# Attention with one group of full transposes a step, 64-row score tiles, and the probabilities scaled on GpSimd

### What does this kernel compute?

```python
# q, k, v: (4, 8, 576, 64): batch, heads, rows, head size; nine chunks of 64 rows
scores = scale * np.matmul(q_c, k_c.transpose(0, 1, 2, 4, 3))      # 64 x 64 for each chunk
scores = scores - np.max(scores, axis=-1, keepdims=True)
attn = np.exp(scores)
attn = attn / (np.sum(attn, axis=-1, keepdims=True) + 1e-09)
out = np.matmul(attn, v_c)
x = out.transpose(0, 2, 1, 3).reshape(B * S, H * D)                # 2304 x 512

h = x @ w_in                                                       # 512 x 2048
x = (h - np.tanh(h)) @ w_out
# then: gate, and for e in 0..7: out += P[:, e:e + 1] * (np.maximum(x @ w1[e], 0) @ w2[e])
```

### What does the change do?

Each step has one group of transposes on TensorE, `turn(s)`: four of q, four of k, one that takes the last 64 rows of q and of k together, and five of the probabilities of step s-3, all of them of 128 rows. Two copies on ScalarE take the whole group out of PSUM in place of five. The scores are 20 products a step, with 64 rows of contraction and 64 columns, one for each head of each tile, and kT's zeros are gone. The product with v is of step s-5 in iteration s, where it was of i-2. The multiplication with the inverse row sums is GpSimd's, in its own program order: scale of i-3, interleaving of q of i+1, loads of v of i-2. v lies in the memory of `dn_lo`, so five of the splits of the second weights come after the attention. The first loads of k are issued by ScalarE's queue. Five groups of `up` stand among the last iterations in place of three, and the steps are written out with no loop.

```diff
-            for i in range(STEPS + LAG):
-                if i == LAG:
+            pair_heads(0)
+            for i in range(STEPS + 3):
+                if i == 2:
...
-                if i < STEPS:
-                    pair_heads(i)
-                if i >= LAG:
-                    load_v(i - LAG)
+                if i >= 3:
+                    scale_probs(i - 3)
+                if i + 1 < STEPS:
+                    pair_heads(i + 1)
+                if 2 <= i < STEPS + 2:
+                    load_v(i - 2)
...
+            def scale_probs(i):
+                p3 = prob[i % 2].rearrange("p (c s) -> p c s", s=CH)
+                pool.wait_ge(row_sum, 3 * i + 3)
+                pool.tensor_tensor(p3, p3, rsum[i % 2].unsqueeze(2).to_broadcast([128, 2 * NPAIR, CH]),
+                                   ALU.mult).then_inc(prob_ready, 1)
+
             def load_v(i):
-
                 j, b, par = i // B, i % B, i % 2
-
                 wait(pool, attended, i - 1)
                 for h in range(2):
                     pool.dma_start(v_in[par][h * CH:(h + 1) * CH, :, h * HD:(h + 1) * HD],
...
+            def copy_turned(s):
+
+                part = slice(0 if s < STEPS else 2, 3 if s >= 3 else 2)
+                act.wait_ge(turned, s + 1)
+                nc.scalar.activation(turned_sb[s % 2][:, part, 0:FULL], T_ps[:, part, :], ACT.Copy).then_inc(copied, 1)
+                nc.scalar.activation(turned_sb[s % 2][:, part, FULL:S],
+                                     TAIL_ps[:, 0:3 * CH].rearrange("p (x s) -> p x s", x=3)[:, part, :],
+                                     ACT.Copy).then_inc(copied, 1)
...
-                nc.vector.reciprocal(rsum, rsum).then_inc(row_sum, 1)
-                dve.wait_ge(row_sum, 3 * i + 3)
-                nc.vector.tensor_tensor(p3, p3, per_row(rsum), ALU.mult).then_inc(prob_ready, 1)
+                nc.vector.reciprocal(rsum[i % 2], rsum[i % 2]).then_inc(row_sum, 1)
...
+            def turn(s):
+
+                last = None
+                wait(pe, copied, 2 * s)
+                if s < STEPS:
+                    pe.wait_ge(q_paired, s + 1)
+                    pe.wait_ge(k_loaded[s % 2], 64 * (s // 2 + 1))
+                    for c in range(RUN):
+                        nc.tensor.transpose(T_ps[:, 0, :].rearrange("p (t c) -> p c t", c=RUN)[:, c, :],
+                                            q_in[s % 2][:, c, :], ident)
+                    for c in range(RUN):
+                        nc.tensor.transpose(T_ps[:, 1, c * 128:(c + 1) * 128], k_in[s % 2][:, c, :], ident)
+                    last = nc.tensor.transpose(TAIL_ps[:, 0:128], tail_in[s % 2], ident)
+                if s >= 3:
+                    i = s - 3
+                    pe.wait_ge(prob_ready, i + 1)
+                    for c in range(NPAIR):
+                        dst = T_ps[:, 2, c * 128:(c + 1) * 128] if c < RUN else TAIL_ps[:, 128:256]
+                        last = nc.tensor.transpose(dst, prob[i % 2][:, c * 128:(c + 1) * 128], ident)
                 last.then_inc(turned, 1)
...
+            def score(i):
+                pe.wait_ge(copied, 2 * (i + 1))
                 wait(pe, shifted, i)
+                last = None
                 for n in range(2 * NPAIR):
-                    c = min(n, NCH - 1)
-                    last = nc.tensor.matmul(S_ps[64 * (n % 2):64 * (n % 2) + 64, (n // 2) * 128:(n // 2 + 1) * 128],
-                                            qT[u % 2][:, c * CH:(c + 1) * CH], kT[:, c * 128:(c + 1) * 128],
-                                            start=True, stop=True)
+                    c, half = min(n, NCH - 1), slice(64 * (n % 2), 64 * (n % 2) + 64)
+                    for h in range(2):
+                        rows = slice(h * HD, (h + 1) * HD)
+                        last = nc.tensor.matmul(S_ps[half, h, (n // 2) * CH:(n // 2 + 1) * CH],
+                                                turned_sb[i % 2][rows, 0, c * CH:(c + 1) * CH],
+                                                turned_sb[i % 2][rows, 1, c * CH:(c + 1) * CH], start=True, stop=True)
                 last.then_inc(scored, 1)
...
+            turn(0)
+            score(0)
+            turn(1)
+            for s in range(2, STEPS):
+                if s >= 5:
+                    attend(s - 5)
+                turn(s)
+                score(s - 1)
+            attend(STEPS - 5)
+            turn(STEPS)
+            score(STEPS - 1)
+            attend(STEPS - 4)
+            turn(STEPS + 1)
+            up(0, 0, fresh=True, groups=[0])
+            attend(STEPS - 3)
+            up(0, 0, fresh=True, groups=[1])
+            turn(STEPS + 2)
+            up(0, 0, fresh=True, groups=[2])
+            attend(STEPS - 2)
+            up(0, 0, fresh=True, groups=[3])
+            attend(STEPS - 1)
+            up(0, 0, fresh=True, groups=range(4, AHEAD))
...
+                        if s == 0:
+                            for j in range(AHEAD):
+                                weight_lo(0, KF + j)
```

More of the change, by code:

```diff
@@ L37, in build @@
     ROUNDS = 8
[L38 to L47, removed]
+    LASTB = STEPS - B
+    EARLY = {13: (0,), 14: (1,), 15: (2, 3)}
+    SPLIT = {14: (0,), 15: (1,), 16: (2, 3), 17: (4, 5), 18: (6, 7)}
+    AHEAD = 5
     NT = N // 128
@@ L127, in build @@
         q_runs = [raw[:, RING - 2 + b, :].rearrange("p (h r) -> p h r", h=2) for b in range(2)]
[L130 to L137, removed]
+        q_in = [carve(FULL).rearrange("p (c h) -> p c h", h=128) for _ in range(2)]
+        k_in = [carve(FULL).rearrange("p (c h) -> p c h", h=128) for _ in range(2)]
+        tail_in = [carve(128) for _ in range(2)]
+        turned_sb = [carve(3 * S).rearrange("p (x s) -> p x s", x=3) for _ in range(2)]
         prob = [carve(NPAIR * 128) for _ in range(2)]
-        probT = carve(S)
         rmax = carve(2 * NPAIR)
-        rsum = carve(2 * NPAIR)
+        rsum = [carve(2 * NPAIR) for _ in range(2)]
         ident = carve(128)
         wg_raw = carve(KD * E).rearrange("p (k e) -> p k e", k=KD)
-        T_ps, S_ps, O_ps = (ps[:, b * 512:b * 512 + n] for b, n in ((0, S), (2, NPAIR * 128), (6, S)))
-        PT_BANK = 4
+        v_at = nc.alloc_sbuf_tensor_at("v_at", [128, 2, NCH, 128], fp32, offset=dn_lo_at)
+        v_in = [v_at[:, x, :, :] for x in range(2)]
+        T_ps = ps[:, 0:3 * 512].rearrange("p (x s) -> p x s", x=3)
+        TAIL_ps = ps[:, 3 * 512:3 * 512 + 256]
+        S_BANK = 4
+        S_ps = ps[:, S_BANK * 512:(S_BANK + 2) * 512].rearrange("p (h x) -> p h x", h=2)[:, :, 0:NPAIR * CH]
+        O_ps = ps[:, 6 * 512:6 * 512 + S]
         def acc_of(pair):
@@ L226, in build @@
         turned = sem("turned")
[L227 removed]
+        copied = sem("copied")
         scored = sem("scored")
@@ L319, in wait, with up_bank @@
                 eng.wait_ge(semaphore, value)
[L321 to L336, removed]
+        def up_bank(g, f):
+            return 4 if g == 0 and f == 2 else f % UPB
         block = ctx.enter_context(nc.Block())
@@ L342, in _, with load_q @@
         def _(sp):
-            def load_q(j, b, i):
-                par = b % 2
+            def load_q(i):
+                j, b, par = i // B, i % B, i % 2
                 wait(sp, q_paired, i - 1)
@@ L349, in load_q, with load_k @@
                     sp.dma_start(q_runs[par][:, h, :],
-                                 q[b, ds(2 * j + h, 1), 0:FULL, :].rearrange("h (p c) d -> p (h c d)", c=RUN)
+                                 q[b, 2 * j + h, 0:FULL, :].rearrange("(p c) d -> p (c d)", c=RUN)
                                  ).then_inc(q_loaded[par], 16)
[L353 to L360, removed]
-                                 ).then_inc(k_loaded[par], 16)
[L362 to L373, removed]
+            def load_k(i):
+                j, b, par = i // B, i % B, i % 2
+                wait(sp, turned, i - 1)
+                for x, src in enumerate((q, k)):
+                    sp.dma_start(tail_in[par][x * CH:(x + 1) * CH, :].rearrange("p (h d) -> p h d", h=2),
+                                 src[b, 2 * j:2 * j + 2, FULL:S, :].rearrange("h p d -> p h d")
+                                 ).then_inc(k_loaded[par], 16)
+                if i:
+                    for h in range(2):
+                        sp.dma_start(k_in[par][:, :, h * HD:(h + 1) * HD],
+                                     k[b, 2 * j + h, 0:FULL, :].rearrange("(c p) d -> p c d", p=128)
+                                     ).then_inc(k_loaded[par], 16)
             def load_chunk(s, j, src):
@@ L415, in load_pair @@
                                      ).then_inc(row_loaded[row], 16)
[L417 to L422, removed]
-            chunks = 0
-            for b in range(B):
-                load_step(HP - 1, b, B * (HP - 1) + b)
-                for j in range(chunks, EARLY_CHUNKS[b]):
+            load_q(0)
+            chunks = 0
+            for i in range(STEPS):
+                load_k(i)
+                if i + 1 < STEPS:
+                    load_q(i + 1)
```

(203 more changed lines are left out.)

15 lines of the change are left out of this document (8 added, 7 removed).

### Where does the old version spend its time?

The page is one execution under the profiler, slowest core; times in us unless marked ns, Lnnn a source line. Parts: engine busy times, 40 slices in busy tenths (PEclk is TensorE's granted clock), DMA queues, the critical chain, the costliest instruction groups (busy, mean ns, idle before and its releaser), DMA issues.

```text
span 2021.8 us, 30820 instructions
## 1 busy us (share of the span) xinstructions
PE 1994.6 (99%) x11031; PEld 1828.4 (90%) x11031; DVE 1106.0 (55%) x1767; ACT 781.4 (39%) x1481; POOL 545.9 (27%) x732
## 2 busy tenths in 40 slices
PE   7999999999999999999999999999999999999999
PEld 5799999999888999888999889998899998899988
DVE  5853334446875665545655556555456554555553
ACT  5732223234523444333443334443334433344432
POOL 3300000000433233333233333333323333333330
PEclk9999999999999999999999999999999999999999
DMA  5620001033212222112532122221252221122211
GB/s 146 167 74 1 1 22 53 2 108 120 84 48 68 73 73 73 62 58 66 192 94 73 52 68 77 73 72 54 63 200 84 74 68 57 62 73 73 73 62 42
DMA packets 97009, 150.89 MB, mean 75 GB/s; under 512 B 32688, under 2 KB 52656, under 8 KB 96944
## 3 DMA queue, kind: packets, MB, share of 16 engines
q1 hardware_dynamic: 78000, 94.94, 15.3%
q0 software_dynamic: 18944, 55.07, 8.6%
HBM read 134.23 MB, written 15.73 MB: 74 GB/s over the span
## 4 chain that ended last, share of the span: by engine, by line
PE 93%; DVE 2%; ACT 2%; DMA 1%; issue 1%; POOL 1%; SPq 0%; POOLq 0%; DVEq 0%; ACTq 0%
PE ps L1603 12%; PE ps L1601 12%; PE ps L1599 12%; PE ps L1538 11%; PE ps L1540 11%; PE ps L1539 11%; PE ps L1417 7%; PE ps L1419 7%; PE ps L1418 7%; DMA up_raw<-in_moe_w 1%; PE ps L1360 1%; ACT acc L568 1%; PE ps L1339 1%; PE ps L1350 1%; PE ps L1372 1%
## 5 line engine op out<-in xcount | busy, mean ns | idle before, releaser
L1603 PE MATMUL ps<-dn_hi,h_lo 128*128 128x512 f32 x1152 | 449.5, 390 | 0.0
L1601 PE MATMUL ps<-dn_lo,h_hi 128*128 128x512 f32 x1152 | 449.4, 390 | 0.0
L1599 PE MATMUL ps<-dn_hi,h_hi 128*128 128x512 f32 x1152 | 448.6, 389 | 0.0
L510 POOL DMA_DIRECT2D up_raw<-in_moe_w x288 | 209.0, 730 | 683.2 <-DVE up_lo L1042 235.3
L1538 PE MATMUL ps<-X_hi,up_hi 128*128 128x384 f32 x768 | 258.5, 337 | 2.7 <-ACT sum_a L742 1.4
L1540 PE MATMUL ps<-X_hi,up_lo 128*128 128x384 f32 x768 | 257.8, 336 | 0.0
L1539 PE MATMUL ps<-X_lo,up_hi 128*128 128x384 f32 x768 | 257.4, 335 | 0.0
L1603 PEld LDWEIGHTS ps<-dn_hi,h_lo 128*128 128x128 f32 x1152 | 216.2, 188 | 45.2
L1601 PEld LDWEIGHTS ps<-dn_lo,h_hi 128*128 128x128 f32 x1152 | 216.2, 188 | 43.2
L1599 PEld LDWEIGHTS ps<-dn_hi,h_hi 128*128 128x128 f32 x1152 | 216.3, 188 | 42.9
L1116 DVE SCALAR_TENSOR_TENSOR acc<-ps,P,acc 128x512 f32<-128x512 f32 x126 | 94.6, 751 | 278.6 <-PE ps L1603 278.6
(11 more groups left out here) (152 smaller groups left out, 3534.6 us busy)
## 6 DMA issues: line engine op xcount, KB each, us to landing
dn_raw<-in_moe_w SPq DMA_DIRECT2D x192, 256.0 KB, 2.6
up_raw<-in_moe_w POOLq DMA_DIRECT2D x96, 256.0 KB, 3.2
up_raw<-in_moe_w POOLq DMA_DIRECT2D x192, 128.0 KB, 2.9
xs<-X_hi SPq DMA_DIRECT2D x28, 192.0 KB, 2.4
xs<-X_lo SPq DMA_DIRECT2D x28, 192.0 KB, 2.6
acc<-in_v POOLq DMA_DIRECT2D x32, 144.0 KB, 3.4
X_hi<-xs SPq DMA_DIRECT2D x6, 768.0 KB, 4.2
X_lo<-xs SPq DMA_DIRECT2D x6, 768.0 KB, 5.7
```

Of the source, the lines that this page charges most:

```text
L510: pool.dma_start(up_raw[:, at * 256:at * 256 + width].rearrange("p (k f) -> p k f", f=128), w1_v[ds(e, 1), :, kt, f * 128:(f + 1) * 128].r ...
L1599: nc.tensor.matmul(dst, hh[:, f, cols], dn_hi[:, f, :], start=f == 0, stop=False, skip_group_check=True)
L1601: nc.tensor.matmul(dst, hh[:, f, cols], dn_lo[:, f, :], start=False, stop=False, skip_group_check=True)
L1603: last = nc.tensor.matmul(dst, hl[:, f, cols], dn_hi[:, f, :], start=False, stop=f == KF - 1, skip_group_check=True)
```

### How fast was the old version?

| What | Value |
|---|---|
| median of three runs | 2020.53 us |
| profiled execution, its own time | 2023.52 us |
| span of its trace | 2021.8 us |
| busy in the span | PE 99%, DVE 55%, ACT 39%, POOL 27% |
| granted TensorE clock, mean | 0.998 |
| 0 to 20 us | PE busy 11.14 us, POOL 6.50 us |
| 20 to 40 us | PE busy 18.09 us, DVE 13.79, ACT 11.64, POOL 4.78 |
| 60 to 80 us | PE busy 18.99 us, DVE 16.81, ACT 15.58, POOL 8.32 |
| 90 to 100 us | PE busy 9.08 us |
| 100 to 110 us | PE busy 6.88 us, granted clock 0.89 |
| 120 to 140 us | PE busy 20.00 us |
| last product with v ends | 112.0 us (in the chain, 110.46 + 1.56) |

### What was predicted before the run?

A 7.0 us cycle through GpSimd was to replace TensorE's 5.1 us slot: 21 us lost over eleven iterations, about 3 in the last three, 1 to 2 by late splits, some 5 given back; about +20 us, 2040 us (2020 to 2055).

### Faster or slower?

The kernel now needs 1.3% more time.

| What | Before | After |
|---|---|---|
| median | 2021.1 us (4 runs) | 2046.37 us (4 runs, 2044.11 to 2048.54) |
| profiled execution, its own time | 2023.52 us | 2044.11 us |
| span of its trace | 2021.8 us | 2042.4 us |
| mean granted TensorE clock | 0.998 | 0.991 |

The changed kernel is slower: the ratio is 1.0128, with a 95% interval of 1.0113 to 1.0144. The forecast was 2040 us (2020 to 2055).

A forecast was written before the change was run, and what follows sets the result against it.

The forecast's parts named there:

- TensorE bound the attention before, with 0.21 us of waiting in a slot of 5.1 us: Steady attention before the change: TensorE sets the 5.1 us slot, and only 0.21 us of it is a wait.
- The change leaves TensorE about the same work, 5.0 us a step: TensorE after the change: transposes about 2.3 us, scores about 1.4, product with v 1.3, so 5.0 us a step.
- The new order closes a cycle through GpSimd: Attention step: v's loads wait for an earlier product with v, scaling follows them on GpSimd, the last five transposes await it.
- The cycle takes 7.0 us: Attention period: scores 1.4, product with v 1.3, loads 1.5, scaling 1.8, five transposes 0.8, hand-overs 0.2; 7.0 us against 5.1.
- Eleven iterations lose 21 us: Attention iterations 5 to 15: the period of 7.0 us against 5.1 costs 21 us in all.
- The late splits of the second weights may add 1 to 2 us: Second weights (w_out): splitting part of them late may add 1 to 2 us.
- The last three iterations cost about 3 us more: Last three iterations: same GpSimd cycle, about 3 us more after the `up` groups have filled part of it.
- Start and seam give 5 us back: Earlier start, and TensorE's 3.1 us of idle time between 100 and 110 us, give back some 5 us together.
- The way to the other side, a scaling of 0.8 us and loads that fit beside it: Attention: step is TensorE's 4.9 us, start and seam gain on top, about 2013 us; chance of faster 0.1.

### Why the prediction came out right, and what in it was wrong

The main cause of the measured loss is a cycle through GpSimd's program order. The loads of v of a step wait for the product with v of two steps earlier, the scaling of the same step stands behind these loads in program order, and the last five transposes of the next group wait for the scaling. It holds TensorE idle for about 2 us in each step, which makes a step 5.86 us at full clock where it was 5.1. With nothing but the scaling moved ahead of the loads the kernel took 2016.81 us, 0.9975 of the kernel before, where the changed kernel took 1.0128 of it. Of the 1.5% between them, about 30 us, the waits are one part and the lower clock that came with them is the other. The dense layer's second product, with w_out, started 30.3 us earlier with that line moved (106.4 us against 136.7); 12.2 us of these also go when the wait is only filled with work, and are the clock's, and the other 18.1 us are left for the waits.

Against the kernel before, the profiled execution of the changed kernel is 20.6 us longer: 14.2 us up to the start of that second product (12.2 of them gone with the wait filled, so that 2.0 are what the cycle costs beyond what the rest of the change gives back), 5.1 us from there to the experts, by the late splits of the second weights, and 1.3 us in the experts.

Step by step:

- *TensorE bound the attention before, with 0.21 us of waiting in a slot of 5.1 us.* This held.
- *The change leaves TensorE about the same work, 5.0 us a step.* This failed. It was left with 3.84 us: 0.74 for the scores, where 1.4 were taken, 1.9 for the fourteen transposes, where 2.3 were, and 1.2 for the product with v. What the cycle took was therefore in part given back: with the cycle open, steps were 4.57 us.
- *The new order closes a cycle through GpSimd.* This held, in the order forecast: product with v, two load issues, scaling, five transposes. The scaling ends TensorE's wait 15 times, for 29.4 us together.
- *The cycle takes 7.0 us.* This step failed. It is 0.77 us (five transposes) + 0.74 (scores) + 1.22 (product with v) + 1.50 (load issues) + 1.27 (scaling) + about 0.35 (hand-overs) = 5.86 us. The load issues, the five transposes and the product with v were right. The scores were taken at 1.4 us, at the rate of the product with v, and took 0.74. The Trainium skill ("TensorEngine Tiling (Array Packing)", Overview, The Solution, and Tiling Modes, Key Properties) says that the array can be made into four independent tiles of 64 by 64, and that different tiles can work in parallel. The trace agrees, without isolating it: a product of 64 columns took 18.5 ns from start to start in tiles of 64 by 64 (the scores, 40 in 0.74 us) and 34 ns in tiles of 128 by 64 (the product with v, 36 in 1.22 us). The scaling was taken at 1.8 us, in proportion to 0.75 us for 256 columns, and took 1.27 us for 640: from these two numbers, and if both are the same kind of work, I estimate the part that grows at 1.35 ns a column and the fixed part at 0.4 us, so a rate read from a short instruction was too high.
- *Eleven iterations lose 21 us.* They lost about 16: the ten steps between the transposes of the first and the last of these iterations took 6.5 us on average, not 7.0. At 5.86 against 5.1 us the cycle alone would lose about 8 us there; the rest is in the five steps that took 6.7 to 7.4 us. With TensorE kept busy by useless transposes, and so at full clock, all steps took 5.86 us and the kernel was 13 us faster than the changed one, 2033.05 us; the product with w_out then starts only 2.0 us later than in the kernel before. So the cycle without its effect on the clock is nearly paid back by the rest of the change.
- *What the forecast left out: TensorE's clock.* With 2 us of idle time in each step the engine fell to 1.2 GHz again and again. The granted clock was 0.83 from 60 to 110 us, the same 40 score instructions took 0.74 us in one step and 1.27 in the next, with a granted clock of 1.00 in 69.30 to 75.00 us and 0.50 in 75.90 to 79.30, and steps took up to 7.4 us. Filling the wait took 12.2 us off the way to the product with w_out. The Trainium skill ("TensorE: Matmul & The Clock Gate", Part 1: The HAM clock gate) names two states of the clock, of which the throttled one is the default that activity releases; the two granted values of the trace, 0.50 and 1.00, agree with two states.
- *The late splits of the second weights may add 1 to 2 us.* They added 5.1 us. With v in another place and the splits as early as before this was gone: the way from the start of the product with w_out to the experts was 393.7 us as before, where the changed kernel needs 398.8, and the kernel took 2039.76 us.
- *The last three iterations cost about 3 us more.* What they cost alone was not separated. The way to the product with w_out grew by 14.2 us and the eleven iterations by about 16, so start, first iterations and last three together gave 1 to 2 us back. TensorE's waits for the scaling in the last three were 3.65, 3.26 and 0.94 us, and the granted clock was 0.74 in 100 to 120 us.
- *Start and seam give 5 us back.* This failed in its parts. The start gave 0.4 us, the first transposes being at 5.40 us where they were at 5.80. The 3.1 us of idle time between 100 and 110 us were not given back: in 100 to 120 us TensorE was busy for 13.08 of 20 us, where it had been for 16.89.
- *The way to the other side, a scaling of 0.8 us and loads that fit beside it.* With the scaling back on VectorE (0.82 us) the kernel took 2013.33 us, the time named for this case, but not by its terms: the step was 4.54 us, and the seam lost 5 us (398.8 us from the product with w_out to the experts, against 393.7) where it was to gain. That the number fits is luck.

So the range held, and 2040 us came near to 2046 us, partly by luck: a cycle taken 1.1 us too long stood in for a clock loss that was not foreseen. The mechanism of the cycle was right; two of its terms and the splits at the seam were mis-sized, the idle time at the seam was not given back, and the clock was missing.

### What carries over to other kernels?

On an engine that works in program order, put what another engine waits for ahead of a load whose buffer comes free late: one line moved was worth about 30 us here, while the place of the scaling (GpSimd or VectorE) made 3.5 us between the medians. When a change makes TensorE wait in each step, price the clock as well as the wait: here it fell in five of ten steps. A kernel with the waits filled by useless work shows which part is the clock's. And memory borrowed from a later stage has its price where that stage begins: ask which preparation it pushes behind the borrower.

### What did the runs show of the hardware?

VectorE's addition of the constant to the ten row sums, 128 by 10 elements, took 0.17 us before. In the changed kernel it took 0.89 us in each of the steps between 29 and 90 us, always beside the scaling on GpSimd, which in the step shown here ran from 54.82 to 56.09 us. VectorE's timeline of that time in the changed kernel:

```profile
55.24 0.89 DVE L853 TENSOR_SCALAR acc<-acc 128x10 f32<-128x10 f32 x1
56.16 0.22 DVE L855 RECIPROCAL acc<-acc 128x10 f32<-128x10 f32 x1
```

It ends as GpSimd's instruction ends. With the scaling moved ahead of the loads the two no longer met, and all 16 of these additions took 0.172 to 0.175 us. The Trainium skill ("GPSIMD Engine Reference", Specifications) says that GpSimd shares its interfaces to SBUF with VectorE, with contention for some of VectorE's instructions. The trace agrees: in the steps looked at, the small instruction ended only when GpSimd's did. Nothing waited for it here, since the scaling that it feeds came a step later.

A second surprise is the size of the clock's part: 196 added transposes made the kernel 13 us faster.
